# Attention, two feed-forward blocks, and where the low parts of the weights' pieces are made

## The chip, the cores and the metric

The kernel runs on one core of a Trainium2 chip. The metric is the device time of one execution in microseconds (us). The core has TensorE (matrix products, PE in the profile; PEld is its weight load), VectorE (DVE), ScalarE (ACT), GpSimd (POOL) and the queue of SyncE (SP), from which all DMAs of this kernel are issued. The engines run in parallel, each through its own program in order, and meet at semaphores.

## The reference

```python
# attention: B, H, S, D = 4, 8, 576, 64; only the 32 largest scores of each row count
scores = scale * np.matmul(q, k.transpose(0, 1, 3, 2))
kth = np.partition(scores, -top_k, axis=-1)[..., -top_k:-top_k + 1]
scores = np.where(scores >= kth, scores, -1000000000.0)
attn = softmax(scores); x = np.matmul(attn, v)        # as 2304 tokens x 512
# first feed-forward: 512 -> 2048 -> 512
h = x @ w_in
x = (h * (1.0 / (1.0 + np.exp(-1.702 * h)))) @ w_out
# second: 512 -> 1024 (twice) -> 1024 -> 512
a = x @ w1; b = x @ w2
out = ((a * b) @ w3) @ w_out
```

(The softmax is written out in the reference; it adds 1e-9 to the sum.)

## The kernel before

**Tiles and slots.** The 2304 tokens are eight chunks of 288. Each chunk has 18 attention tiles of up to 128 rows by 576 scores (144 tiles in all). Every engine's program is a sequence of slots, one per tile, numbered here by `slot.at()`; in one slot an engine works on several tiles at different stages. For slot t:

- TensorE transposes the probabilities of tile t-4 (L630), makes the scores of tile t+2 (L616), runs up to four units of the feed-forward products (L702) and multiplies probabilities by values (L661).
- VectorE finds the 32 largest scores in seven passes, the four maxima L965, L979, L973, L985 and the three replacements L970, L982, L976. In slot t it starts with L965 of tile t; the order is: stage 0 of tile t, stage 4 of tile t-1, one or two gates (L1000), stages 1 and 5, `invert` of tile t-3 (L993), `low_xt` in about every second slot (L1012), a gate, stage 2 (L973), stage 6 of tile t-1 (L985), stage 3 (L976), a gate.
- GpSimd: `add_eps` of t-3 (L1203), `subtract_penalty` of t-2 (L1186), low parts of the gates (L1222), `normalise` of t-3 (L1211), `scale_edges` of t-1 (L1194).
- ScalarE: `penalise` of t-2 (L801), evacuations of TensorE's products (L864, L865 and others), high parts of gates (L877), `high_xt`, `copy_probs` (L819), `copy_scores` (L790), `exponentials` of t-2 (L810).

**The split of the weights.** Products are made in float16: every operand is written as a high part and a low part (what the rounding of the high part left), and three products are added. The weights arrive as 28 pieces of 128x1024 float32: 8 of `w_in`, 8 of `w_out`, and 12 of the second block (w1, w2 and the product w3 w_out, which the kernel makes itself); the last 12 are stored back to HBM in split form and loaded again for every chunk. Piece i belongs to slot 16+i (`SPLIT_SLOTS`). SyncE loads it into one of two buffers of `stage` in its slot 15+i, when the low part of piece i-2 has been made. At the end of ScalarE's slot 16+i `high_piece` scales the piece into float16 (L907) and scales the raw piece in place as well (L908). At the end of GpSimd's slot 16+i `low_piece` subtracts the one from the other (L1226):

```python
def low_piece(i):                       # GpSimd
    pool.wait_ge(piece_high, 2 * (i + 1))
    pool.tensor_tensor(piece_place(i, 1), piece_source(i), piece_place(i, 0), ALU.subtract
                       ).then_inc(piece_low[i % 2], 1)
```

For i from 16 on SyncE stores the split piece in slot 17+i (two DMAs), and `high_piece` of piece i waits for the stores of piece i-2, since the split buffers are two as well. Before the pieces' slots and in the first of them VectorE also looks for the peaks of the weights (L1016), from which the scales come. The slots with the gates of the first chunk are 23 to 28, those of the second start at 41; slots 29 to 32 have no products of the feed-forward, 33 to 37 have those of `w_out`.

**Order.** All orders are written out by hand; nothing is planned at run time. TensorE's first use of `w_in` waits for pieces 0 to 3 in slot 23, that of `w_out` for pieces 8 and 9 in slot 33. In slot 45 SyncE waits until all 12 stored pieces are in HBM and loads the first six units of the second block, which TensorE uses from slot 46.

Of the kernel before, what the change touches and what calls it, by code (L numbers as in the profile page):

```python
# [8 lines left out]
ALU = mybir.AluOpType  # L9
AXIS = mybir.AxisListType  # L10
ACT = mybir.ActivationFunctionType
# [70 lines left out]
SPLIT_SLOTS = {16 + i: i for i in range(28)}  # L82
FIRST_LOAD_SLOT = 45
PIECES = 8
# [178 lines left out]
def build(nc, q_in, k_in, v_in, w_in_d, w_out_d, w1_d, w2_d, w3t_d, wo2_d, out_d, wx_d, w3o_d):  # L263
# [142 lines left out]
    def piece_source(i):  # L406

        if i < 2 * PIECES or second_piece(i)[0] == 2:
            flat = stage[:, i % 2, :]
            return flat if i < 2 * PIECES else flat.rearrange("p (u k j) -> p u k j", u=2, k=KD)  # L410
        return stage[:, i % 2, :].rearrange("p (k u j) -> p u k j", u=2, k=KD)
# [7 lines left out]
    def piece_scale(i):  # L419

        index = i // PIECES + 1 if i < 2 * PIECES else second_piece(i)[0] + 3
        return scale[:, index:index + 1]

    with nc.Block() as block:
# [357 lines left out]
        def _(act):  # L782
# [112 lines left out]
            def high_piece(i):  # L895
                act.wait_ge(piece_loaded[i % 2], 16 * (i // 2 + 1))
                if i == 0:
                    act.wait_ge(w_scaled, 1)
                if i == PIECES:

                    act.wait_ge(product_done, WBLK)
                if i == 2 * PIECES:
                    act.wait_ge(second_scaled, 1)
                if i >= 2 * PIECES:

                    wait(act, piece_stored[i % 2], 2 * 16 * ((i - 2 * PIECES) // 2))
                act.activation(piece_place(i, 0), piece_source(i), ACT.Copy, scale=piece_scale(i)).then_inc(piece_high, 1)  # L907
                act.activation(piece_source(i), piece_source(i), ACT.Copy, scale=piece_scale(i)  # L908
                               ).then_inc(piece_high, 1)

            def step(chunk):
                for slot in slots(chunk):
# [39 lines left out]
        def _(dve):  # L952

            def search(t, stage):

                if not t.exists():
                    return
                tops = top[:, t.ring(4), :]
                row = sc[:, t.ring(RING), :]
                rest = wk[:, t.ring(2), :]  # L960
                if stage == 0:

                    wait(dve, exp_done, t.count(-3))
                    wait_alone(dve, s_copied, t.count(1), passed_dve)
                    nc.vector.max(tops[:, 0:8], row).then_inc(search_a, 1)  # L965
                elif stage == 1:

                    wait(dve, search_b, t.count(-3, 3))
                    wait_alone(dve, search_a, t.count(1, 4), passed_dve)
                    nc.vector.match_replace(rest, tops[:, 0:8], row, FLOOR).then_inc(search_a, 1)  # L970
                elif stage == 2:
                    wait_alone(dve, search_a, t.count(2, 4), passed_dve)
                    nc.vector.max(tops[:, 8:16], rest).then_inc(search_a, 1)  # L973
                elif stage == 3:
                    wait_alone(dve, search_a, t.count(3, 4), passed_dve)
                    nc.vector.match_replace(rest, tops[:, 8:16], rest, FLOOR).then_inc(search_a, 1)  # L976
                elif stage == 4:
                    wait_alone(dve, search_a, t.count(4, 4), passed_dve)
                    nc.vector.max(tops[:, 16:24], rest).then_inc(search_b, 1)  # L979
                elif stage == 5:  # L980
                    wait_alone(dve, search_b, t.count(1, 3), passed_dve)
                    nc.vector.match_replace(rest, tops[:, 16:24], rest, FLOOR).then_inc(search_b, 1)  # L982
                else:
                    wait_alone(dve, search_b, t.count(2, 3), passed_dve)
                    nc.vector.max(tops[:, 24:32], rest).then_inc(search_b, 1)  # L985
# [76 lines left out]
            def make_scales(which, first, n):  # L1062
# [19 lines left out]
                else:  # L1082
                    chain(nc.vector.scalar_tensor_tensor(w_all[:, :], down[:, 3:4], 1.0 / AB_SCALE, down[:, 4:5],
                                                         ALU.mult, ALU.mult))
                    nc.vector.tensor_tensor(w_all[:, :], w_all[:, :], down[:, 5:6], ALU.mult).then_inc(second_scaled, 1)

            def peak_x2(c):

                wait_alone(dve, x2_copied, c.count(KD, KD), passed_dve)
                nc.vector.tensor_reduce(x2_peak[:, 0:1], x2s[:, :, :].rearrange("p k n -> p (k n)"), AXIS.X, ALU.max,  # L1090
                                        apply_absolute_value=True).then_inc(x2_peaked, 1)
                wait_alone(dve, x2_peaked, c.count(1, 1), passed_dve)
                nc.vector.tensor_scalar(diag[:, 0, :], ident[:, :], x2_peak[:, 0:1], None, ALU.mult
                                        ).then_inc(x2_diag_set, 1)
# [25 lines left out]
            def step(chunk):  # L1120
                for slot in slots(chunk):
                    new, old = slot, slot.next(-1)
                    start = slot.at()
                    units, before = units_in(slot), units_in(slot.next(-1))
                    peak_for, scale_for, low_for = (period_at(slot, i) for i in (X2_SPREAD - 1, X2_SPREAD, X2_SPREAD + 2))
                    if low_for is not None:
                        low_x2(low_for)
                    search(new, 0)
                    search(old, 4)
                    for u in before[1:-1]:  # L1130
                        gate(u)
                    search(new, 1)
                    search(old, 5)
                    invert(slot.next(-3))
                    low_xt(slot.next(-5))
                    if scale_for is not None:
                        scale_x2(scale_for)
                    if start == V_SCALE_SLOT:
                        read_peaks(0, 0, 1)
                        make_scales(0, 0, 1)  # L1140
                    if start == W_SCALE_SLOT:
                        read_peaks(1, 1, 2)
                        make_scales(1, 1, 2)
                    if start == SECOND_SCALE_SLOT:
                        read_peaks(2, 3, 3)
                        make_scales(2, 3, 3)
                    for u in before[-1:]:
                        gate(u)
                    search(new, 2)
                    search(old, 6)  # L1150
                    if peak_for is not None:
                        peak_x2(peak_for)
                    search(new, 3)
                    for u in units[:-1][:1]:
                        gate(u)
                    if start in (1, 2, 3):
                        see_v(start)
                    if start == V_SCALE_SLOT - 1:
                        dve.wait_ge(peaks_found, 4)
                        set_diagonals([(0, 0, 4)])  # L1160
                    if start in W_PEAK_SLOTS:
                        see_weight(W_PEAK_SLOTS[start])
                    if start == W_SCALE_SLOT - 1:
                        dve.wait_ge(peaks_found, 12)
                        set_diagonals([(1, 4, 4), (2, 8, 4)])
                    if start in W1_PEAK_SLOTS:
                        see_second(W1_PEAK_SLOTS[start])
                    if start in W3O_PEAK_SLOTS:
                        see_product(W3O_PEAK_SLOTS[start])
                    if start == SECOND_SCALE_SLOT - 1:  # L1170
                        dve.wait_ge(second_found, 4)
                        dve.wait_ge(w3o_seen, WBLK)
                        set_diagonals([(3, 12, 2), (4, 14, 2), (5, 16, 8)])
# [6 lines left out]
        def _(pool):  # L1180
# [40 lines left out]
                    high, low, signal = abp[0][:, u.i, :], abp[1][:, u.i, :], ab_low  # L1221
                pool.tensor_tensor(low, gf[:, u.ring, :], high, ALU.subtract).then_inc(signal, 1)  # L1222

            def low_piece(i):
                pool.wait_ge(piece_high, 2 * (i + 1))
                pool.tensor_tensor(piece_place(i, 1), piece_source(i), piece_place(i, 0), ALU.subtract  # L1226
                                   ).then_inc(piece_low[i % 2], 1)

            def step(chunk):
                for slot in slots(chunk):  # L1230
                    before = units_in(slot.next(-1))
                    add_eps(slot.next(-3))
                    subtract_penalty(slot.next(-2))
                    for u in before[:-1]:
                        low_gate(u)
                    normalise(slot.next(-3))
                    for u in before[-1:]:
                        low_gate(u)
                    scale_edges(slot.next(-1))
                    if slot.at() in SPLIT_SLOTS:  # L1240
                        low_piece(SPLIT_SLOTS[slot.at()])

            pool.memset(ones[:, :], 1.0).then_inc(ones_set, 1)
            pool.memset(vn[0:P - KR, KB, :], 0.0).then_inc(zeros_set, 1)
# [34 lines left out]
```

## Time and profile before

| | |
|---|---|
| median of three runs | 1186.43 us (1185.82 to 1186.81) |
| the profiled execution | 1186.13 us, of which the span from first to last instruction is 1184.3 us |
| TensorE busy | 1061.7 us, 90% of the span |
| VectorE busy | 905.8 us, 76% |
| ScalarE busy | 701.7 us, 59% |
| GpSimd busy | 586.9 us, 50% |
| mean granted TensorE clock | 0.965 of full |
| GpSimd's subtraction of pieces, L1226 | 28 instructions, 2.13 us each |
| ScalarE's two scalings of pieces, L907 and L908 | 28 each, 1.13 to 1.14 us each |

Busy shares are means over the span. The profile also gives for each engine what ended its idle time, and the chain of work that ended last; both can be asked for a window of the span. In a row of the timeline the recorded time of an operation of VectorE or ScalarE reaches a little into the next one.

### The profile page before, as it was taken

How to read it: one execution, taken by the hardware profiler on the slowest of the kernel's cores; microseconds unless marked ns; L12 is line 12 of the kernel's file. 1: busy time of each engine (PE TensorE's matmuls, PEld its weight loads, DVE VectorE, ACT ScalarE, POOL GpSimd, SP SyncE). 2: the span in 40 equal slices, each digit the busy share in tenths (PEclk: the TensorE clock that was granted, in tenths of full speed). 3: DMA queues.
4: the chain of work that ended last, by engine and by line, in shares of the span. 5: the costliest groups of instructions: out<-in, count | busy, mean ns of one | idle time of the engine just before them, and what ended most of it. 6: DMA issues, size and time to landing. Idle time of an engine off the chain costs nothing.

```text
span 1184.3 us, 27642 instructions
## 1 busy us (share of the span) xinstructions
PE 1061.7 (90%) x9452; PEld 759.8 (64%) x9452; DVE 905.8 (76%) x1979; ACT 701.7 (59%) x1450; POOL 586.9 (50%) x806
## 2 busy tenths in 40 slices
PE   2497888578789999999999998999999999999979
PEld 0243446356557776777677776777677767877757
DVE  4999998977799859987898789976997799413010
ACT  2354678867796549654875577555865586435112
POOL 1333467766686427643675356543763475404001
PEclk9999989769789999999999999999999999999989
DMA  9953432437443132442123142603140304033145
GB/s 295 390 169 107 124 128 72 114 109 211 161 139 111 54 83 70 125 101 84 50 81 84 46 108 58 169 21 115 28 136 3 92 17 120 11 91 89 55 128 144
DMA packets 63472, 127.15 MB, mean 107 GB/s; under 512 B 5728, under 2 KB 22624, under 8 KB 61536
## 3 DMA queue, kind: packets, MB, share of 16 engines
q1 hardware_dynamic: 63328, 125.33, 35.7%
q8 instruction: 78, 1.28, 0.5%
q14 instruction: 66, 0.54, 0.2%
HBM read 112.20 MB, written 13.11 MB: 106 GB/s over the span
## 4 chain that ended last, share of the span: by engine, by line
PE 55%; DVE 17%; issue 11%; POOL 10%; ACT 3%; DMA 2%; SPq 1%; DVEq 0%; ACTq 0%; POOLq 0%
PE ff_ps L702 42%; PE x_T_ps L661 5%; PE probs_T_ps L630 4%; PE scores_ps L616 4%; DVE peaks L1016 3%; POOL scores L1186 2%; POOL piece_split L1226 2%; DVE top L973 2%; DVE search L982 2%; DVE search L976 2%; DVE top L965 2%; DVE search L970 2%; POOL scores L1211 1%; DMA out<-y_out 1%; POOL w_out_low L1226 1%
## 5 line engine op out<-in xcount | busy, mean ns | idle before, releaser
L1186 POOL TENSOR_TENSOR scores<-scores,penalty 128x576 f32<-128x576 f32 x144 | 204.5, 1420 | 133.5 <-ACT penalty L801 125.6
L702 PE MATMUL ff_ps<-x_high,w_ring 128*128 128x288 f16 x1024 | 196.1, 288 | 6.9 <-DVE x_low L1117 6.9
L630 PE MATMUL probs_T_ps<-identity,scores 128*128 128x128 f32 x720 | 114.8, 293 | 55.9 <-POOL scores L1211 52.9
L801 ACT ACTIVATE penalty<-scores,edges 128x576 f32<-128x576 f32 x144 | 111.6, 775 | 86.7 <-POOL edges L1194 84.5
L702 PE MATMUL ff_ps<-x_T_high,w_in_high 128*128 128x288 f16 x512 | 149.3, 292 | 7.8 <-ACT gate L865 3.9
L702 PE MATMUL ff_ps<-x_T_low,w_in_high 128*128 128x288 f16 x512 | 148.7, 290 | 0.0
L702 PE MATMUL ff_ps<-x_T_high,w_in_low 128*128 128x288 f16 x512 | 148.7, 290 | 0.0
L702 PE MATMUL ff_ps<-g_high,w_out_high 128*128 128x288 f16 x512 | 147.7, 288 | 0.0
L702 PE MATMUL ff_ps<-g_low,w_out_high 128*128 128x288 f16 x512 | 147.4, 288 | 0.0
L702 PE MATMUL ff_ps<-g_high,w_out_low 128*128 128x288 f16 x512 | 147.4, 288 | 0.0
L702 PE MATMUL ff_ps<-x_low,w_ring 128*128 128x288 f16 x512 | 147.2, 288 | 0.0
L1211 POOL TENSOR_SCALAR scores<-scores,inverse_total 128x576 f32<-128x576 f32 x144 | 111.3, 773 | 58.2 <-DVE inverse_total L993 57.0
L810 ACT ACTIVATE scores<-scores,edges 128x576 f32<-128x576 f32 x144 | 111.4, 774 | 48.4 <-POOL scores L1186 47.9
L630 PEld LDWEIGHTS probs_T_ps<-identity,scores 128*128 128x128 f32 x720 | 84.3, 148 | 81.1 <-POOL scores L1211 65.7
L1222 POOL TENSOR_TENSOR g_low<-gate,g_high 128x288 f16<-128x288 f32 x128 | 103.5, 819 | 61.2 <-ACT g_high L877 60.8
L661 PE MATMUL x_T_ps<-probs_T,v_rows 128*64 128x128 f32 (+1 forms) x1920 | 113.0, 270 | 22.6 <-DVE x_T_low L1012 10.9
L616 PE MATMUL scores_ps<-keys,queries 64*64 64x288 f32 (+1 forms) x1280 | 112.6, 459 | 20.9 <-DMA keys<-k_T 11.2
L702 PEld LDWEIGHTS ff_ps<-x_high,w_ring 128*128 128x128 f16 x1024 | 100.5, 98 | 47.8 <-issue 21.5
L661 PEld LDWEIGHTS x_T_ps<-probs_T,v_rows 128*64 128x64 f32 x1920 | 95.4, 147 | 48.6 <-issue 48.6
L819 ACT ACTIVATE probs_T<-probs_T_ps 128x640 f32<-128x640 f32 x144 | 101.0, 701 | 33.7 <-PE probs_T_ps L630 32.6
L965 DVE MAX8 top<-scores 128x8 f32<-128x576 f32 x144 | 107.9, 750 | 2.0 <-issue 2.0
L973 DVE MAX8 top<-search 128x8 f32<-128x576 f32 x144 | 107.7, 748 | 0.2
(88 smaller groups left out, 2203.8 us busy)
## 6 DMA issues: line engine op xcount, KB each, us to landing
w_ring<-second_weights SPq DMA_DIRECT2D x192, 256.0 KB, 2.7
queries<-q_T SPq DMA_DIRECT2D x32, 288.0 KB, 4.5
keys<-k_T SPq DMA_DIRECT2D x16, 576.0 KB, 8.2
second_weights<-piece_split SPq DMA_DIRECT2D x24, 256.0 KB, 4.4
out<-y_out SPq DMA_DIRECT2D x32, 144.0 KB, 1.8
v_rows<-v_rows_in SPq DMA_DIRECT2D x8, 512.0 KB, 4.1
w_T<-w_T_in SPq DMA_DIRECT2D x1, 4096.0 KB, 38.3
whole_weight<-w_in SPq DMA_DIRECT2D x2, 2048.0 KB, 14.5
```

The source lines that it names most:

```text
L616: last = nc.tensor.matmul(ps[col:col + queries.stop - queries.start, half, 0:HALF], qx[rows, t.g, i, queries], kx[rows, t.g, i, half * HAL ...
L630: last = nc.tensor.transpose(ptp[:, j * P:(j + 1) * P], row[:, min(j * P, S - P):min((j + 1) * P, S)], ident[:, :])
L661: last = nc.tensor.matmul(xq[odd * D:(odd + 1) * D, cols], vn[:, j, first:first + D], pt[:, tile.ring(2), j * P + queries.start:j * P + qu ...
L702: last = nc.tensor.matmul(out, stationary[i], moving[j], start=first and n == 0, stop=last_one and n == 2)
L801: act.activation(pen[:, :], sc[:, t.ring(RING), :], ACT.Relu, bias=thr[:, r:r + 1], scale=-PENALTY).then_inc(pen_done, 1)
L810: act.activation(row, row, ACT.Exp, bias=negm[:, r:r + 1], scale=SCALE, accum_out=total[:, r:r + 1]).then_inc(exp_done, 1)
L819: act.activation(pt[:, t.ring(2), :], ptp[:, 0:PADDED], ACT.Copy).then_inc(pt_copied, 1)
L965: nc.vector.max(tops[:, 0:8], row).then_inc(search_a, 1)
L973: nc.vector.max(tops[:, 8:16], rest).then_inc(search_a, 1)
L1186: pool.tensor_tensor(row, row, pen[:, :], ALU.subtract).then_inc(masked_done, 1)
L1211: pool.tensor_scalar(row, row, rinv[:, r:r + 1], 1.0, ALU.mult, ALU.mult).then_inc(norm_done, 1)
L1222: pool.tensor_tensor(low, gf[:, u.ring, :], high, ALU.subtract).then_inc(signal, 1)
```

## The change

ScalarE no longer scales the raw piece in place, and `piece_high` counts one per piece. GpSimd's `low_piece` goes. VectorE makes the low part in one step from the raw piece: raw times scale, minus the high part, stored as float16. It does so one slot later than GpSimd did, in the middle of slot 17+i, between stage 2 of its own tile and stage 6 of the tile before. For pieces 16 to 27 the buffer has an order of four axes, and the low part is made in two instructions of 128x512; for pieces 0 to 15 in one of 128x1024. What SyncE, TensorE and ScalarE wait for keeps its names and counts.

```diff
                 act.activation(piece_place(i, 0), piece_source(i), ACT.Copy, scale=piece_scale(i)).then_inc(piece_high, 1)
-                act.activation(piece_source(i), piece_source(i), ACT.Copy, scale=piece_scale(i)
-                               ).then_inc(piece_high, 1)
...
+            def low_piece(i):
+
+                dve.wait_ge(piece_high, i + 1)
+                low, source, high = piece_place(i, 1), piece_source(i), piece_place(i, 0)
+                for u in range(2) if i >= 2 * PIECES else [None]:
+                    view = (lambda a: a) if u is None else (lambda a: a[:, u, :, :])
+                    last = nc.vector.scalar_tensor_tensor(view(low), view(source), piece_scale(i), view(high),
+                                                          ALU.mult, ALU.subtract)
+                last.then_inc(piece_low[i % 2], 1)
...
                     search(new, 2)
+                    if slot.next(-1).at() in SPLIT_SLOTS:
+                        low_piece(SPLIT_SLOTS[slot.next(-1).at()])
                     search(old, 6)
...
-            def low_piece(i):
-                pool.wait_ge(piece_high, 2 * (i + 1))
-                pool.tensor_tensor(piece_place(i, 1), piece_source(i), piece_place(i, 0), ALU.subtract
-                                   ).then_inc(piece_low[i % 2], 1)
...
-                    if slot.at() in SPLIT_SLOTS:
-                        low_piece(SPLIT_SLOTS[slot.at()])
```

## Rows read from the trace of the kernel before

**Rows 1.** The page: busy time of each engine over the whole span.
```profile
PE 1061.7 (90%) x9452; PEld 759.8 (64%) x9452; DVE 905.8 (76%) x1979; ACT 701.7 (59%) x1450; POOL 586.9 (50%) x806
```

**Rows 2.** Windows cut at slot starts: busy (instructions) per engine, clock, DMA share, GB/s.
```profile
135.65:174.87 39.22, 30.72 (x202) 16.15 (x201) 38.51 (x76) 28.67 (x45) 25.17 (x28) 0.91 0.46 155
174.87:227.09 52.22, 41.07 (x344) 29.19 (x344) 47.06 (x101) 45.21 (x94) 39.26 (x44) 0.89 0.36 95
227.09:310.51 83.42, 60.84 (x532) 42.35 (x533) 61.44 (x140) 59.30 (x95) 57.00 (x64) 0.77 0.49 146
310.51:346.15 35.64, 31.54 (x257) 21.84 (x255) 31.20 (x65) 31.08 (x62) 26.48 (x28) 0.84 0.39 130
346.15:410.00 63.85, 63.76 (x615) 47.06 (x615) 57.78 (x133) 42.72 (x92) 37.60 (x59) 1.00 0.37 110
```

**Rows 3.** Waits in slots 29 to 40: waiter <- cause, total us, times, longest.
```profile
DVE inverse_total L993 <- POOL total_eps L1203: 22.0, 12, 2.1
...
POOL piece_split L1226 <- ACT piece L908: 17.8, 8, 2.6
```

**Rows 4.** Timeline over one slot: start us, us, engine, line, [idle before <-releaser].
```profile
258.94 0.16 DVE L993 RECIPROCAL inverse_total<-total_eps 128x1 f32<-128x1 f32 x1 [1.79 <-POOL total_eps L1203]
...
258.99 1.41 POOL L1186 TENSOR_TENSOR scores<-scores,penalty 128x576 f32<-128x576 f32 x1
...
263.46 2.14 POOL L1226 TENSOR_TENSOR piece_split<-piece,piece_split 128x1024 f16<-128x1024 f32 x1 [2.18 <-ACT piece L908]
...
260.43 0.78 ACT L810 ACTIVATE scores<-scores,edges 128x576 f32<-128x576 f32 x1 [2.24 <-POOL scores L1186]
...
261.21 1.13 ACT L907 ACTIVATE piece_split<-piece,scale 128x1024 f16<-128x1024 f32 x1
262.25 1.13 ACT L908 ACTIVATE piece<-piece,scale 128x1024 f32<-128x1024 f32 x1
```

**Rows 5.** VectorE operations with two SBUF inputs: by line, then by window.
```profile
L1117 DVE SCALAR_TENSOR_TENSOR x_low<-x_out,x_scale,x_high x8: 1404/1407/1948, 336.7 to 1143.0; 128x1152 f16<-128x1152 f32 x8
...
L1000 DVE SCALAR_TENSOR_TENSOR gate<-tanh,gate x128: 431/452/2102, 180.9 to 1079.7; 128x288 f32<-128x288 f32 x128
...
L1000 DVE SCALAR_TENSOR_TENSOR gate<-tanh,gate 128x288 f32<-128x288 f32 x87 | 50.1, 582 | 0.0
...
L1000 DVE SCALAR_TENSOR_TENSOR gate<-tanh,gate 128x288 f32<-128x288 f32 x16 | 13.9, 875 | 0.7 <-ACT gate L865 0.7
...
L1000 DVE SCALAR_TENSOR_TENSOR gate<-tanh,gate 128x288 f32<-128x288 f32 x10 | 7.0, 698 | 0.4 <-ACT gate L865 0.4
```

**Rows 6.** Timeline: a gate of VectorE beside a piece subtraction of GpSimd.
```profile
211.44 2.13 POOL L1226 TENSOR_TENSOR w_out_low<-piece,w_out_high 128x1024 f16<-128x1024 f32 x1 [1.72 <-ACT piece L908]
...
211.79 2.10 DVE L1000 SCALAR_TENSOR_TENSOR gate<-tanh,gate 128x288 f32<-128x288 f32 x1
```

**Rows 7.** Timeline in slot 18, where VectorE runs without a gap.
```profile
145.82 0.75 DVE L973 MAX8 top<-search 128x8 f32<-128x576 f32 x1
146.49 0.74 DVE L985 MAX8 top<-search 128x8 f32<-128x576 f32 x1
...
145.75 0.75 POOL L1211 TENSOR_SCALAR scores<-scores,inverse_total 128x576 f32<-128x576 f32 x1 [1.71 <-DVE inverse_total L993]
```

**Rows 8.** Timeline in slot 45, a slot with gates and no piece.
```profile
350.20 0.75 DVE L973 MAX8 top<-search 128x8 f32<-128x576 f32 x1
...
350.60 0.73 POOL L1222 TENSOR_TENSOR g_low<-gate,g_high 128x288 f16<-128x288 f32 x1 [0.63 <-ACT g_high L877]
```

**Rows 9.** DMA issues, slots 29 to 44: count, KB, median us to landing.
```profile
second_weights<-piece_split SPq DMA_DIRECT2D x24, 256.0 KB, 4.4
piece<-w SPq DMA_DIRECT2D x8, 512.0 KB, 4.0
...
keys<-k_T SPq DMA_DIRECT2D x2, 576.0 KB, 9.3
```

**Rows 10.** Window over five TensorE slots (33 to 37); columns as in rows 2.
```profile
254.21:289.80 35.59, 35.59 (x313) 25.50 (x313) 25.91 (x59) 25.66 (x43) 23.24 (x26) 0.91 0.65 183
```

## The prediction

> **What bounds the kernel now.** I read the page first, then windows cut at slot starts, then the waits and the timeline inside them. On the page TensorE looks like the bound [rows 1], but that is a mean. From slot 45 on (346 us) it is busy 63.76 of 63.85 us at the full clock [rows 2]; nothing done to pieces touches that part, and whenever slot 45 starts earlier or later, the end moves by as much. The pieces lie in slots 16 to 44, and there TensorE has gaps. The reader is to see three kinds of stretch.
>
> In slots 17 to 22 VectorE works 38.51 of 39.22 us [rows 2]: VectorE bounds. In slots 29 to 40 it is idle 22.0 of 83.42 us, always before `invert`, for GpSimd's `add_eps` [rows 2, 3]. Why is seen in one slot [rows 4]: subtraction of the penalty 258.99 to 260.40, exponentials from 260.43, first scaling 261.21, second 262.25, then only, at 263.46, GpSimd's piece (2.13), and behind it in GpSimd's queue the `add_eps` and the subtraction of the next slot. That is a ring through two engines: 1.41 + 0.78 + 1.04 + 1.13 + 2.13 and handovers, 6.95 us per slot. GpSimd waits 17.8 us there for the second scaling [rows 3]. In slots 23 to 28 and 41 to 44 the ring and VectorE (with gates) both press.
>
> **What it removes.** L908 and L1226 both lie on that ring: 1.0 + 2.13 us per slot. What is left of it, some 3.8 us, is below any other engine's slot, so the wait before `invert` goes whole. In slots 17 to 22 they hid behind VectorE and give back only VectorE's 0.7 us of idle time [rows 2].
>
> **What it adds: the price of one low part.** The trace has the same operation on other tiles: L1117, 128x1152, 1.405 us; and L1000, 128x288, 0.44 undisturbed [rows 5]. Recorded times reach 0.08 into the next operation (L973 lasts 0.75, the next starts 0.67 later [rows 7]), so they cost 1.33 and 0.36, or 1.12 ns per element between them. A piece of 1024 costs 1.33 - 0.14 = 1.19; two of 512 cost 2 x 0.61 = 1.23. Bounds: 1024/1152 of 1.405, which is 1.25, above, and the slope alone, 1.15, below. In all 16 x 1.19 + 12 x 1.23 = 33.8 us of new work for VectorE.
>
> **The wait beside it.** A gate of VectorE that met GpSimd's L1226 took 2.10 us, until just after that ended: started at 211.79, GpSimd's work over at 213.57, then 0.3 more [rows 6]. L1117 once took 1.948 [rows 5]. Maxima, with one large input, keep 0.75 beside GpSimd's work [rows 7, 8]. So an operation of VectorE with two SBUF inputs waits for GpSimd's whole instruction. The Trainium skill says the same (page "SBUF — State Buffer", section "Who interferes with whom"): a VectorE instruction with two SBUF inputs and a GpSimd one that reads SBUF exclude each other, whoever starts first. By that rule, which these rows bear out, moving work between the two is no full relief, since GpSimd is blocked for each new 1.2 us as well. What it costs depends on the position. The gates now lose less: L1226 is what they met longest. Their excess was 16 x (0.875 - 0.44) = 7.0 us in slots 23 to 28 and 10 x (0.698 - 0.44) = 2.6 in 41 to 44; in slots without pieces they average 0.582, an excess of 0.14 [rows 5]. A low part in a slot without gates starts when L973 ends. In slot 18 that is 146.49, and `normalise` runs 145.75 to about 146.5 [rows 7]: it meets nothing; without the 0.25 of `low_xt` it waits 0.25. In a slot with gates it would start at 350.87 and meet a low gate that runs 350.60 to 351.31 [rows 8]: 0.44. Bounds: 0 and a whole subtraction, 1.41.
>
> **The sum, by stretches.** VectorE sets all of them now, so a stretch is its busy time (less 0.08 to 0.09 for each idle gap that goes, since the recorded tail is then overlapped), less the old excess of the gates, plus low parts and new waits:
>
> - Slots 17 to 22: 39.22 - 0.7 + 6 x 1.19 + 3 x 0.25 = 46.4, so **+7.2**.
> - Slots 23 to 28: 47.06 - 0.3 - 7.0 + 6 x 1.19 = 46.9; gates 16 x 0.14 = 2.2, low parts 6 x 0.44 = 2.6, and 1.0, an estimate for the last gate meeting GpSimd's work that the low part held up: 52.7 against 52.22, **+0.5**.
> - Slots 29 to 40: 61.44 - 12 x 0.09 + 4 x 1.19 + 8 x 1.23 = 75.0, and 5 slots without `low_xt` at 0.25: 76.2 against 83.42, **-7.2**.
> - Slots 41 to 44: 31.20 - 0.3 - 2.6 - (1.948 - 1.405) + 4 x 1.23 = 32.7; gates 1.4, low parts 1.8, last gates 0.3: 36.2 against 35.64, **+0.5**.
> - DMAs: the buffer comes free about 5 us later against ScalarE's next use. A low part ends at about 4.85 us of VectorE's slot (two maxima 1.34, two replacements 1.62, `invert` and half a `low_xt` 0.2, L973 0.67, the part itself), and ScalarE's `high_piece` of that buffer would come 2.55 into the next slot: 4.0 us apart in a slot of 6.3; the load lands in 4.0, a store in 4.4 [rows 9], issued about 0.9 later. So ScalarE waits some 1.3 us in the later slots, before it would start `penalise` anyway (0.7 to spare): free. Where keys (9.3 us [rows 9]) stand ahead in the queue it isn't, the subtraction slides onto a low part, and half of 1.41 is lost: **+0.7**, once.
>
> TensorE in slots 33 to 37 runs without a gap, 35.59 us, partly at the lower clock [rows 10], where VectorE would now want 5 x 6.3 = 31.5. It can start 2.5 us earlier than VectorE's slot 33, since its transposes wait only for `normalise` of slot 32, so it ends some 1.6 late in slot 38, and only `low_xt` behind it minds, from 2.5 on. I cost it at nothing; without that cover it is 1 to 4 us.
>
> Sum: +7.2 + 0.5 - 7.2 + 0.5 + 0.7 = +1.7 us, on 1186.13 gives 1187.8; the profiled execution lies 0.3 below the median, so **1188.1 us**. A trade: what the ring loses in the middle VectorE has paid at the start.
>
> **The rivals.**
>
> *Slower: low parts meet subtractions.* If ScalarE falls behind (late loads, gates), `penalise` and with it the subtraction of the penalty slide from the start of VectorE's slot to its middle, where the low part stands. Then it waits 0.7 on average in 22 slots (23 to 44), 15.4 instead of the 1.25 + 2.6 + 1.8 + 1.0 + 0.3 = 7.0 counted: +8.4, 1196.5. Against it: where VectorE bounds, ScalarE is busy 59.30 us in slots 29 to 40 [rows 2] less 12 x 1.04, so 47 of 76. The result turns slower from (6.95 + 0.7) / 22 = 0.35 us of wait per piece on. The rule of the Trainium skill's SBUF page named above is what would do it.
>
> *Faster: relief is worth more.* With GpSimd's 2.13 us gone from the gate slots, gates and low parts could fall between its instructions: -2.2 - 2.6 - 1.0 - 1.4 - 1.8 - 0.3, and no DMA term: -10 at most; half of it, -5, is the likely form, 1183; the clock (0.77 in the middle, 0.84 in 41 to 44 [rows 2]) could add 2 us, as TensorE has shorter gaps before slot 44.
>
> *TensorE takes over in slots 33 to 37.* Its 35.59 us [rows 10] are not shortened and VectorE waits in `low_xt`: up to +4, 1192.
>
> *The new order does nothing in the middle*, because another wait takes the ring's place (`invert` still late). Then slots 29 to 40 gain nothing: +7.2, 1195. Only ScalarE's chain could do that, and it has lost 1.04 itself.
>
> **Chances.** The forecast, an even trade within 4 us: 0.50. Faster by relief: 0.20. Low parts meeting subtractions: 0.15. TensorE in the middle: 0.09. No gain in the middle: 0.06. A measurement tells 0.2% (2.4 us) from no change: faster below 1184.1, slower above 1188.8. The first case, centred at 1188.1, gives about 0.09 faster, 0.33 same, 0.08 and more slower; with the others 0.26 faster, 0.37 same, 0.37 slower. Range: 1180 (relief with the clock) to 1197 (collisions everywhere).
>
> **What would show it.** Low parts of 1.27 us recorded undisturbed; slots 17 to 22 taking 46 us with VectorE without a gap; slots 29 to 40 taking 76, with no wait before `invert`; slot 45 starting near 348. Wrong would be: low parts at 2 us or more; VectorE idle behind ScalarE's `high_piece` (then the DMAs are the new ring); or TensorE gapless from slot 33 to 41. The second block's first weights come 3 us later against slot 44; a wait of TensorE for `w_ring` there would be a miss of mine.

## The result, and the profile after

| | before | changed |
|---|---|---|
| median | 1187.33 us (20 runs) | 1183.04 us (20 runs) |
| ratio | | 0.9963, 95% interval 0.9953 to 0.9973 |
| profiled execution | 1186.13 us, span 1184.3 | 1183.63 us, span 1181.8 |

The change makes the kernel 4.3 us (0.4%) faster by the medians, clear of the scatter. I had forecast 1.7 us slower. Nearly all of what follows happens before slot 45, so first the windows cut at the starts of VectorE's slots 17, 23, 29, 41 and 45, as in [rows 2]:

```profile
136.31:182.13 45.82, 32.06 (x210) 17.02 (x212) 45.82 (x83) 23.83 (x41) 13.99 (x24) 0.86 0.40 126
182.13:231.93 49.80, 40.75 (x352) 29.09 (x352) 49.52 (x108) 39.50 (x87) 31.79 (x40) 0.91 0.35 94
231.93:310.30 78.37, 57.06 (x528) 41.44 (x528) 76.92 (x160) 49.41 (x84) 31.55 (x48) 0.83 0.54 160
310.30:344.97 34.67, 31.81 (x274) 21.93 (x274) 34.53 (x74) 26.97 (x59) 18.98 (x25) 0.92 0.41 133
```

The reader is to see the third group of numbers after the comma, VectorE's busy time: 45.82 of 45.82, 49.52 of 49.80, 76.92 of 78.37, 34.53 of 34.67. VectorE now sets all four stretches, as forecast. GpSimd fell from 57.00 to 31.55 us in slots 29 to 40. Against [rows 2] the stretches changed by +6.60, -2.42, -5.05 and -0.97 us. The waits in slots 29 to 40, to be held against [rows 3], VectorE's first and ScalarE's second:

```profile
DVE piece_split L1091 <- ACT piece_split L907: 1.4, 1, 1.4
```

```profile
ACT piece_split L907 <- DMA second_weights<-piece_split: 13.7, 5, 6.0
ACT penalty L801 <- POOL edges L1204: 13.0, 10, 2.1
```

The 22.0 us before `invert` are gone. What VectorE still waits for is one high part, and ScalarE's row says why that was late: it waited for the stores of the split pieces. The new operation by its line (number, shortest, median and longest ns):

```profile
L1091 DVE SCALAR_TENSOR_TENSOR piece_split<-piece,scale,piece_split x24: 727/741/1246, 260.5 to 342.1; 128x512 f16<-128x512 f32 x24
L1091 DVE SCALAR_TENSOR_TENSOR w_in_low<-piece,scale,w_in_high x8: 1258/1265/1344, 139.8 to 193.1; 128x1024 f16<-128x1024 f32 x8
L1091 DVE SCALAR_TENSOR_TENSOR w_out_low<-piece,scale,w_out_high x8: 1257/1262/1803, 200.7 to 254.4; 128x1024 f16<-128x1024 f32 x8
```

The whole piece was priced right (1.27 recorded). Two halves take 0.66 us each instead of 0.61, as their recorded 0.74 less 0.08 shows. And most low parts meet little of GpSimd's: of the 16 whole pieces two took 1.80 and 1.78 (slots 28 and 26) and four 0.08 more than the others; of the 24 halves three took 1.22 to 1.25. The gates, which in [rows 5] averaged 0.875 and 0.698 us in slots 23 to 28 and 41 to 44, by window:

```profile
L998 DVE SCALAR_TENSOR_TENSOR gate<-tanh,gate 128x288 f32<-128x288 f32 x16 | 8.3, 521 | 0.0
```

```profile
L998 DVE SCALAR_TENSOR_TENSOR gate<-tanh,gate 128x288 f32<-128x288 f32 x10 | 5.3, 532 | 0.0
```

They are below even the 0.582 of the slots without pieces. Last, TensorE, by the start of its transposes of slot 45, in the changed kernel and then in the one before:

```profile
341.49 0.76 PE L630 MATMUL probs_T_ps<-identity,scores 128*128 128x128 f32 x5
```

```profile
346.00 0.77 PE L630 MATMUL probs_T_ps<-identity,scores 128*128 128x128 f32 x5
```

The same of slot 46, changed and before:

```profile
350.75 0.71 PE L630 MATMUL probs_T_ps<-identity,scores 128*128 128x128 f32 x5
```

```profile
353.50 0.71 PE L630 MATMUL probs_T_ps<-identity,scores 128*128 128x128 f32 x5
```

TensorE's slot 45 is 4.5 us earlier (5.2 when counted from VectorE's slot 17, which in this execution came 0.66 us later), while VectorE's slot 45 is only 1.2 earlier (344.97 against 346.15; 1.8 counted in the same way). Its granted clock in slots 41 to 44 was 0.92 instead of 0.84. From slot 45 on TensorE bounds, and in slots 49 and 50, where VectorE had waited for it, VectorE makes that lead up. Of the 5.2 us TensorE gives 1.8 back before its slot 46, by this wait in its window 330 to 352:

```profile
PE ff_ps L702 <- ACT gate L865: 1.9, 1, 1.9
```

What is left in TensorE's slot 46 (2.75 and the 0.66 of the start, 3.4 us) is what both engines keep from then on.

### The profile page after: what moved, and what is told of

It is laid out like the page before. It is cut to its first block, busy times and chain, and to the rows that moved or that the text cites. A ratio compares the mean times of both kernels' runs of the same rounds, so it can differ in the third digit from the quotient of the medians.

```text
span 1181.8 us, 27626 instructions
## 1 busy us (share of the span) xinstructions
PE 1058.8 (90%) x9452; PEld 758.5 (64%) x9452; DVE 934.8 (79%) x2019; ACT 676.9 (57%) x1422; POOL 533.6 (45%) x778
## 4 chain that ended last, share of the span: by engine, by line
PE 56%; DVE 26%; issue 11%; DMA 4%; ACT 2%; SPq 1%; POOL 1%; DVEq 0%; ACTq 0%; POOLq 0%
PE ff_ps L702 42%; PE x_T_ps L661 5%; PE probs_T_ps L630 4%; PE scores_ps L616 4%; DVE peaks L1014 3%; DVE search L980 3%; DVE search L974 3%; DVE top L971 3%; DVE top L963 3%; DVE search L968 2%; DVE top L983 2%; DMA out<-y_out 2%; DVE gate L998 1%; DMA v_first_quarter<-v_rows_in 1%; DMA second_weights<-piece_split 1%
## 5 line engine op out<-in xcount | busy, mean ns | idle before, releaser
L1221 POOL TENSOR_SCALAR scores<-scores,inverse_total 128x576 f32<-128x576 f32 x144 | 113.8, 791 | 86.3 <-DVE inverse_total L991 85.0
L1232 POOL TENSOR_TENSOR g_low<-gate,g_high 128x288 f16<-128x288 f32 x128 | 106.7, 842 | 66.5 <-ACT g_high L877 66.0
L661 PE MATMUL x_T_ps<-probs_T,v_rows 128*64 128x128 f32 (+1 forms) x1920 | 112.5, 269 | 25.0 <-DVE x_T_low L1010 13.7
L616 PE MATMUL scores_ps<-keys,queries 64*64 64x288 f32 (+1 forms) x1280 | 112.1, 457 | 21.4 <-DMA keys<-k_T 11.5
L971 DVE MAX8 top<-search 128x8 f32<-128x576 f32 x144 | 107.6, 747 | 0.0
```

The lines of the kernel that those rows point to most:

```text
L616: last = nc.tensor.matmul(ps[col:col + queries.stop - queries.start, half, 0:HALF], qx[rows, t.g, i, queries], kx[rows, t.g, i, half * HAL ...
L661: last = nc.tensor.matmul(xq[odd * D:(odd + 1) * D, cols], vn[:, j, first:first + D], pt[:, tile.ring(2), j * P + queries.start:j * P + qu ...
L1221: pool.tensor_scalar(row, row, rinv[:, r:r + 1], 1.0, ALU.mult, ALU.mult).then_inc(norm_done, 1)
```

## The experiments

To compare the runs I take from each trace the start of VectorE's first maximum in each slot and its distance to the same in the kernel before, set to zero at slot 17 (slot 16 where the edit acts there). In e6 and e9 slots 17 to 22 hold one low part more, 1.2 us of what stands under slot 23. By slot 53 all is settled. The column of the medians is each run's median less that of the kernel before, measured beside it; the last one is their ratio.

| run | slot 23 | 29 | 41 | 45 | 53 | by medians | ratio, 95% interval |
|---|---|---|---|---|---|---|---|
| changed kernel | +6.6 | +4.2 | -0.9 | -1.8 | -3.4 | -4.3 | 0.9963, 0.9953 to 0.9973 |
| e1_early_only | +6.6 | +5.1 | +5.1 | +5.2 | +5.2 | +6.7 | 1.0061, 1.0045 to 1.0078 |
| e2_late_only | 0.0 | -2.6 | -8.6 | -9.3 | -10.8 | -7.6 | 0.9939, 0.9923 to 0.9954 |
| e3_no_scaling | -0.8 | -3.9 | -13.6 | -16.9 | -16.9 | -16.9 | 0.9862, 0.9842 to 0.9883 |
| e4_scaling_kept | +6.4 | +3.7 | -1.4 | -3.5 | -5.1 | -5.4 | 0.9957, 0.9943 to 0.997 |
| e5_pool_slot_later | +1.2 | -0.9 | -6.4 | -6.4 | -5.7 | -7.7 | 0.9941, 0.9928 to 0.9954 |
| e6_low_at_slot_start | +9.9 | +6.7 | +9.5 | +10.0 | +8.4 | +8.2 | 1.0064, 1.0051 to 1.0077 |
| e7_store_first | +6.6 | +5.2 | -1.4 | -2.7 | -4.3 | -4.3 | 0.9959, 0.9946 to 0.9973 |
| e8_changed_again | +6.6 | +4.2 | -1.0 | -1.9 | -3.4 | -3.5 | 0.9965, 0.9953 to 0.9978 |
| e9_start_whole_only | +9.9 | +6.5 | -1.0 | -2.0 | -3.5 | -2.4 | 0.9974, 0.9964 to 0.9985 |
| e10_mixed | 0.0 | -1.1 | -9.1 | -10.9 | -12.4 | -12.9 | 0.9889, 0.9871 to 0.9906 |
| e11_late_again | +0.3 | -1.1 | -6.3 | -8.0 | -9.6 | -8.1 | 0.9921, 0.9905 to 0.9937 |
| e12_pool_mid_slot | -0.8 | -3.9 | -11.4 | -13.3 | -11.1 | -11.5 | 0.9899, 0.9883 to 0.9914 |

My theory after the result was the balance: a loss in slots 17 to 22, where VectorE bounds, and a gain in 23 to 44, where the ring did. The rival: the gain has nothing to do with that division.

**One part of the pieces alone.** Which pieces go the new way is decided by their number; the rest keep ScalarE's second scaling and GpSimd's subtraction, and the count in `piece_high` follows.

```diff
+def on_gpsimd(i):
+    return i >= 6            # e1; i < 6 in e2 and e11
...
+                if on_gpsimd(i):
+                    act.activation(piece_source(i), piece_source(i), ACT.Copy, scale=piece_scale(i)
+                                   ).then_inc(piece_high, 1)
...
-                    if slot.next(-1).at() in SPLIT_SLOTS:
+                    if slot.next(-1).at() in SPLIT_SLOTS and not on_gpsimd(SPLIT_SLOTS[slot.next(-1).at()]):
```

> VectorE makes the low parts of pieces 0 to 5 alone (its slots 17 to 22); for pieces 6 to 27 ScalarE's second scaling and GpSimd's subtraction are as before. Theory of the balance (in slots 17 to 22 VectorE bounds, and what it is given there goes through to the end): those six slots take 6.6 us more, as in the changed kernel, and nothing is given back: 5 to 7 us slower than before, near 1193. Rival, that the delay is taken up by the 2.5 us of VectorE's waits in slots 23 and 24: 2 to 4 us slower.

> The other part: pieces 0 to 5 stay with ScalarE's two scalings and GpSimd's subtraction, VectorE makes the low parts of pieces 6 to 27. Balance: the changed kernel's gain without its 6.6 us of loss in slots 17 to 22, so 10 to 11 us faster than before, near 1177. Rival, that the early loss is absorbed by later waits: 5 to 7 us faster. If the gain of the changed kernel came from somewhere else than slots 23 to 44 (the load at the start, the clock): about as the changed kernel, 4 us faster.

> The run with VectorE on pieces 6 to 27 alone, again. Its first trace was 11.25 us ahead at slot 53 and gave back 4 us at slots 77, 96 and 132, where ScalarE waited up to 8 us for a store of the output. If that is systematic, the median is again near 1180 and the trace gives back at the same slots; if it is scatter, the places move.

The first six pieces alone cost 6.7 us by the medians; of the 6.6 us that slots 17 to 22 lose, 1.5 are taken up by slots 23 to 28 and nothing afterwards. The other 22 pieces alone gain 7.6 and, in the repetition, 8.1 us. That is less than the 10 to 11 that the balance wanted and more than its rival's 5 to 7; at slot 53 the traces have 10.8 and 9.6. The division is shown in sign: one part of the change costs 5 to 7, the other gives 8 to 11. The sizes do not add up exactly: by the traces at slot 53 +5.2 - 10.8 = -5.6 against -3.4, by the medians -0.9 against -4.3. What stood at slot 53 is in part given back later: the two traces of this kernel lose 4.2 and 3.6 us between slots 53 and 140, in slots 95 and 131 in both (1.3 to 1.6 us each), in slot 77 (1.0) in the first and in 103 and 104 (1.4 each) in the second. The profile shows waits of ScalarE for the store of an output row there, 35.1 us in five instances in the first trace and 33.1 in seven in the second; the kernel before has such waits too, 33.2 us in six. I have no experiment on why they reach TensorE here and not there; that stays open.

**One half of the work alone.** e3 has GpSimd in its old place and leaves ScalarE's second scaling out, so that GpSimd subtracts from the unscaled piece. e4 lets VectorE subtract and keeps the scaling (the factor on VectorE is 1.0).

```diff
# e3, from the kernel before
-                act.activation(piece_source(i), piece_source(i), ACT.Copy, scale=piece_scale(i)
-                               ).then_inc(piece_high, 1)
# e4, from the changed kernel
+                act.activation(piece_source(i), piece_source(i), ACT.Copy, scale=piece_scale(i)
+                               ).then_inc(piece_high, 1)
...
-                    last = nc.vector.scalar_tensor_tensor(view(low), view(source), piece_scale(i), view(high),
+                    last = nc.vector.scalar_tensor_tensor(view(low), view(source), 1.0, view(high),
```

> GpSimd subtracts all pieces, in its old place, but ScalarE does not scale the raw piece in place; what is subtracted from is therefore the unscaled piece, so the low parts of the weights are other numbers. The scaling's share of the ring by itself. If the ring ScalarE to GpSimd sets slots 29 to 40, each becomes 1.04 us shorter (6.95 to 5.9) as far as TensorE lets it (gapless in slots 33 to 37): 7 to 9 us there, 2 to 4 in the slots with gates, none in slots 17 to 22: 9 to 13 us faster than before. Rival, that GpSimd's 2.13 us and its exclusion of VectorE's gates are what counts: 2 to 5 us faster.

> VectorE makes all low parts as in the changed kernel, but ScalarE keeps the scaling in place (VectorE multiplies the scaled piece by 1.0). The other half by itself. If ScalarE has room in the slots without gates (busy 47 of 76 us), it costs there nothing, and up to 0.5 us in each of nine slots with gates: 1 to 4 us slower than the changed kernel, so 0 to 3 us faster than before. Rival, that ScalarE is the bound behind VectorE (it waited 13.7 us for stores in the changed kernel): 6 us or more slower than the changed kernel.

e3 gains 16.9 us, more than I expected and four times what the whole change does. Its windows of slots 17 to 22 and 29 to 40:

```profile
135.41:173.83 38.42, 30.14 (x204) 15.84 (x203) 38.42 (x77) 23.81 (x41) 25.86 (x29) 0.94 0.46 158
...
222.94:296.68 73.74, 58.82 (x532) 40.81 (x533) 61.41 (x140) 48.59 (x83) 56.36 (x63) 0.78 0.53 164
```

83.42 has become 73.74: 0.8 us per slot off a ring from which 1.04 was taken, and VectorE's 38.5 us at the start are untouched. In e4 the same scaling, kept, costs nothing that can be told (-5.4 against -4.3 us). So ScalarE's 1.04 us were dear only because of where they stood, between the exponentials and GpSimd's queue. That refutes, for ScalarE, the idea that any engine's busy time is the price here: my own expectation of 1 to 4 us for e4 was of that kind. (e3 works with other low parts than the kernel; that this leaves its times alone is assumed.)

**The ring opened, the work kept.** The kernel before, with GpSimd's piece one slot later, at the end of the slot (e5) or before `normalise` (e12):

```diff
# e5; in e12 the two added lines stand before normalise(slot.next(-3))
                     scale_edges(slot.next(-1))
-                    if slot.at() in SPLIT_SLOTS:
-                        low_piece(SPLIT_SLOTS[slot.at()])
+                    if slot.next(-1).at() in SPLIT_SLOTS:
+                        low_piece(SPLIT_SLOTS[slot.next(-1).at()])
```

> The kernel before with one edit: GpSimd's low_piece of piece i comes at the end of its slot 17+i instead of 16+i. Both scalings and the 2.13 us subtraction stay; only what it waits for has been ready for a slot, so the ring subtraction, exponentials, two scalings, piece is open. If the ring was the cost and not the work, slots 29 to 40 fall from 6.95 to what VectorE (5.0) and TensorE (35.6 us for slots 33 to 37) allow: 15 to 18 us there, 5 to 8 in the slots with gates: 17 to 25 us faster than before, like the run without the scaling or better. Rival, that GpSimd's 2.13 us themselves (with VectorE's gates waiting behind them) are the cost: 0 to 5 us faster.

> GpSimd's piece a slot later, but before normalise instead of at the slot's end. In the run at the slot's end the ring was open, and a new one set slots 36 to 40: ScalarE waited 14.2 us for stores of the split pieces. Here the piece is made 1 to 3 us earlier, so the stores land earlier. DMA ring theory: 2 to 6 us faster than that run, 1174 to 1178. Rival, that normalise behind the piece comes late for TensorE: equal or slower.

e5 gained 7.7 us, less than half of what I expected, and more than the rival allowed. Five slots of VectorE fell to 4.88 us, its own work without any wait, but every second one from 34 on took 7 to 10.5. ScalarE's waits between 227 and 350 us:

```profile
ACT piece_split L907 <- DMA second_weights<-piece_split: 14.2, 4, 4.8
ACT scores L810 <- POOL scores L1186: 3.5, 9, 0.9
ACT w_out_high L907 <- DMA piece<-w_out: 2.6, 2, 2.0
```

The old ring was replaced by another, through the two split buffers: low part, store, high part of the piece after next. VectorE meets it as a wait for `x_T_high`, which stands behind `high_piece` in ScalarE's queue (8.6 us in slots 29 to 40; another 8.0 us it still waits before `invert`). e12 makes the piece earlier in the slot; ScalarE's waits for the stores fall from 14.2 to 7.8 us and the time by 3.8 us more (medians 1179.8 and 1175.67, each against its own runs of the kernel before). Not all of that is the stores: at slot 53 e12 is 5.4 us ahead of e5, and 2.0 of them arise before slot 23, where `high_piece` of e5 waits for loads (5.6 us) and no piece is stored. Both do all of the kernel's work. e12 is clearly faster than the changed kernel; e5's interval and the changed kernel's just touch.

**The position on VectorE.** e6 moves the low part from the middle of the slot to its start; e9 does so for pieces 0 to 15 alone, which are one instruction.

```diff
# e6
+                    if slot.next(-1).at() in SPLIT_SLOTS:
+                        low_piece(SPLIT_SLOTS[slot.next(-1).at()])
                     if low_for is not None:
                         low_x2(low_for)
...
                     search(new, 2)
-                    if slot.next(-1).at() in SPLIT_SLOTS:
-                        low_piece(SPLIT_SLOTS[slot.next(-1).at()])
                     search(old, 6)
```

> The changed kernel with VectorE's low part at the start of slot 17+i instead of its middle. The piece's buffer comes free 3.5 us earlier, so ScalarE's 13.7 us of waiting for the stores and VectorE's 1.45 us in slot 37 go; against it, the low part now stands where GpSimd's subtraction of the penalty starts (0.3 us into the slot): it starts first and delays that by about 1 us, which only ScalarE notices. DMA theory: 1 to 3 us faster than the changed kernel. Exclusion theory (the position decides): 3 us or more slower than the changed kernel, since subtraction and low part meet in every slot.

> VectorE's low part at the slot's start for pieces 0 to 15, which are one instruction, and in the middle, as in the changed kernel, for pieces 16 to 27, which are two. In the run with all at the start the second half waited 1.34 us behind GpSimd's subtraction, which had got in between the halves, and the first half or a whole piece waited only in slots 18 and 22. Theory, that it is the gap between the two instructions that costs: only those two waits (1.15 us each) remain, so 1 to 4 us slower than the changed kernel, at 1185 to 1188. Rival, that the start of the slot is a bad place for any low part (VectorE holds up GpSimd's subtraction by 0.8 us in every slot): over half of the 12 us of the run with all at the start, 1190 or more.

e6 is 12.5 us slower than the changed kernel by the two distances to before, with no wait of VectorE for any other engine's result that explains it: in slots 29 to 40 it is busy 86.17 of 86.17 us. The timeline of e6 (VectorE, then GpSimd) shows where the time is:

```profile
258.77 2.54 DVE L1091 SCALAR_TENSOR_TENSOR piece_split<-piece,scale,piece_split 128x512 f16<-128x512 f32 x2
```

```profile
259.30 1.48 POOL L1196 TENSOR_TENSOR scores<-scores,penalty 128x576 f32<-128x576 f32 x1 [0.59 <-ACT penalty L801]
```

```profile
246.17 1.27 DVE L1091 SCALAR_TENSOR_TENSOR w_out_low<-piece,scale,w_out_high 128x1024 f16<-128x1024 f32 x1
```

```profile
246.70 2.01 POOL L1196 TENSOR_TENSOR scores<-scores,penalty 128x576 f32<-128x576 f32 x1 [0.59 <-ACT penalty L801]
```

The two halves take 2.54 us together instead of 1.4. GpSimd's subtraction becomes ready 0.53 us into the first half; when that ends it goes in between, and the second half, started at 259.43, ends only after the subtraction has (260.78): it takes 1.88 us instead of 0.74. Slots 29 to 40 take 7.8 us more than in the changed kernel.

Such a wait meets 11 of the 12 pieces in halves. A whole piece keeps its turn, as in the second pair of rows: in nine of the slots 19 to 31 the 1.27 us piece holds the subtraction up instead (recorded up to 2.01 us rather than 1.41), and VectorE loses nothing. Only in slots 18 and 22, where the subtraction started 0.06 us first, did a whole piece wait. The Trainium skill has the rule behind it (page "SBUF — State Buffer", section "SBUF: two separate sides"): whichever of the two starts first keeps the shared ports for its whole instruction. The trace agrees, and shows that "whole instruction" is the point: the first half did not keep them for the second.

e9 bears it out: with the halves back in the middle, two whole pieces (slots 18 and 22) wait 1.15 us each, and that is all that the start of the slot costs. By slot 41 they are made up: slots 23 to 28 take 1.0 us less than in the changed kernel and slots 36 and 37 1.2 less, with ScalarE waiting 10.9 us for stores instead of 13.7. At slot 53 e9 stands where the changed kernel does (-3.5 and -3.4). By the medians it is 1.9 us slower than the changed kernel (-2.4 against -4.3) or 1.1 (against e8's -3.5), with intervals that overlap: at the lower end of the 1 to 4 expected, or nothing. The theory of a bad place for any low part wanted 6 or more and is refuted.

**Stores before loads**, and **the changed kernel again**:

```diff
# e7: SyncE, slot `at`
+                    if at is not None and at - 1 in SPLIT_SLOTS and SPLIT_SLOTS[at - 1] >= 2 * PIECES:
+                        store_piece(SPLIT_SLOTS[at - 1])
                     if at is not None and at + 1 in SPLIT_SLOTS:
                         load_piece(SPLIT_SLOTS[at + 1])
-                    if at is not None and at - 1 in SPLIT_SLOTS and SPLIT_SLOTS[at - 1] >= 2 * PIECES:
-                        store_piece(SPLIT_SLOTS[at - 1])
```

> The changed kernel with SyncE issuing the stores of piece i before the load of piece i+2 (both wait for the same low part). ScalarE's waits for the stores, up to 6.0 us in five slots, become 0.4 us shorter each, and its loads 1 us later. If they matter only in slot 37, nothing that can be told: within 1 us of the changed kernel. If DMAs are a new ring in slots 33 to 44: 3 us or more either way.

> The changed kernel itself, beside these, to have its time on the same chip: 4 us faster than before by its medians. In its trace I look whether the 1 to 2 us that its first trace gave back after slot 53 come again at the same places; if they move, they are scatter of the clock and of DMAs.

In e7 ScalarE waits for loads instead (8.6 us, four times) and VectorE's 1.45 us in slot 37 are gone, but the time, 4.3 us below before, cannot be told from e8's 3.5. By the traces at slot 53 e7 is 0.9 us ahead of both. Which of the two is issued first matters by no more than that in the changed kernel. e8's trace repeats the first one slot by slot within 0.2 us up to slot 53. After it the first gives back 2.0 us up to slot 140 and e8 0.6. Most places are the same (slots 81, 99, 113 and 117, 0.3 to 0.6 us each), so they are no scatter of this kernel; what differs is slot 77 (1.1 us) and slot 104 (0.5), lost in the first alone, and slot 95 (0.3), in e8 alone.

**The parts together.** e10 takes each piece the way that its slot can best bear: 0 to 5 as before, 6 to 15 on GpSimd a slot later, 16 to 27 on VectorE.

```diff
# e10; on_gpsimd(i) is i < 16, and ScalarE scales those pieces in place
+                    if slot.at() in SPLIT_SLOTS and SPLIT_SLOTS[slot.at()] < 6:
+                        low_piece_pool(SPLIT_SLOTS[slot.at()])
+                    if slot.next(-1).at() in SPLIT_SLOTS and 6 <= SPLIT_SLOTS[slot.next(-1).at()] < 2 * PIECES:
+                        low_piece_pool(SPLIT_SLOTS[slot.next(-1).at()])
```

> The pieces by what bounds their slots: 0 to 5 as before (GpSimd, same slot), 6 to 15 on GpSimd a slot later (ring open), 16 to 27 on VectorE in the middle of the slot. From the slot tables of the runs with parts alone: about 0 at slot 23, -5 to -7 over slots 24 to 32, -4 over 33 to 44, -1.5 after: 11 to 14 us faster than before, 1174 to 1177. If the parts do not add, because a store or TensorE takes over, 7 to 8 us faster like the two best exact ones so far.

1174.2 us, 12.9 below before and in the middle of what was expected. Its windows of slots 17 to 22 and 29 to 40:

```profile
136.31:175.53 39.22, 30.80 (x202) 16.18 (x201) 38.51 (x76) 28.67 (x45) 25.38 (x29) 0.92 0.46 155
...
226.68:302.06 75.38, 57.56 (x537) 40.18 (x536) 72.62 (x157) 53.51 (x88) 42.06 (x54) 0.79 0.60 174
```

It has the lowest median of the kernels that do all the work. Its advantage over e12, 0.9889 against 0.9899, is within both intervals.

## Why the prediction was wrong

Two steps failed. The waits beside GpSimd that I put on top of the two stretches with gates were to take 9.3 us and took 4.5. And the sum ended at VectorE's slot 45, where TensorE's lead, which carries over to the end, was larger by 1.55 us. With the first put right the forecast would have been a gain.

**What bounds, and what is removed: right.** The ring set slots 29 to 40, and all of the 22.0 us of waiting before `invert` went. e3 and e5 show the ring from two other sides.

**Slots 17 to 22: right.** +7.2 forecast, +6.6 measured, VectorE without a gap; e1 shows that this is a loss that goes through to the end, all but 1.5 us. The 0.6 us too much are mostly the three waits behind `normalise`, put at 0.25 each and measured at 0.08. I had taken the overlap of the records for the wait, and the wait was shorter each time: in slot 17 the low part starts 0.28 us before `normalise` ends and takes 0.08 longer, in slot 26 it overlaps a low gate by 0.70 and takes 0.52 longer, in slot 32 of e6 1.34 and 1.14.

**Slots 23 to 28 and 41 to 44: the terms that failed.** I had +0.5 and +0.5; measured are -2.4 and -1.0. The stretches' own work was right (46.9 and 32.7, with halves at 0.66 rather than 0.61 some 33.1); the waits put on top were not: 5.8 and 3.5 us forecast, 2.9 and 1.6 by difference. The low parts were to meet a low gate for 0.44 us in each slot, from a row of slot 45 [rows 8]. In fact the low part starts just as GpSimd's `normalise` ends in six of the ten slots; in four it waits, 0.5 us each. In four of the six that is no chance: the gate before L971 holds `normalise` up, both start when it ends, and L971 takes 0.67 us and `normalise` 0.75 (in slot 25 the low part starts at 200.67, `normalise` ends at 200.69). The low gate behind it is what waits, on GpSimd. The gates were to keep an excess of 0.14 and have 0.08 to 0.09. The rest of the forecast, 1.0 and 0.3 for last gates, was an estimate without a row, and there was nothing there. This was the rival "relief is worth more", to which I gave 0.20: 4.4 us where its likely form had 5. That the median came out at its 1183 is luck in part: the other misses (-0.6 us at the start, +1.45 in slots 29 to 40, -1.55 after slot 45) nearly cancel.

**Slots 29 to 40: right sign, 2.1 us too much.** -7.2 forecast, -5.05 measured. Of it 0.7 is the price of the halves (eight pieces at 1.32 instead of 1.23). The DMA term belongs here too: 0.7 forecast, once, for keys ahead in the queue. It came in slots 36 to 38 (6.7, 7.75 and 7.07 us; other slots took 6.3 to 6.5), behind stores and not keys. ScalarE waited for the split pieces' stores until 286.58, six us, and the subtraction slid onto the low part of slot 38, as the mechanism had it, with `normalise` behind it getting in between the two halves there (0.5 us), but also with VectorE's own wait of 1.45 and three slots instead of one:

```profile
286.58 1.15 ACT L907 ACTIVATE piece_split<-piece,scale 128x1024 f16<-128x1024 f32 x1 [6.04 <-DMA second_weights<-piece_split]
```

```profile
287.77 1.42 DVE L1091 SCALAR_TENSOR_TENSOR piece_split<-piece,scale,piece_split 128x512 f16<-128x512 f32 x2 [1.45 <-ACT piece_split L907]
```

TensorE, costed at nothing in slots 33 to 37, was not late enough to bound; that was right. (The terms that I listed for the end of a low part, 4.85 us into the slot, add up to 5.0; it ended at 4.8 to 4.9. Nothing hangs on it.)

**After slot 45: missing.** The sum stopped at VectorE's slot 45 and took the rest as shifted by as much. That "whenever slot 45 starts earlier or later, the end moves by as much" is not so for VectorE's slot 45. What carries over is TensorE's lead: its slot 45 started 5.2 us earlier, its slot 46 3.4. In every trace both engines are at slot 53 as far from the kernel before as TensorE was at its slot 46 (within 0.2 us: +5.2 in e1, -16.9 in e3, -5.9 in e5, -11.1 in e12, +8.4 in e6). All runs with VectorE on the late pieces show this 1.5 to 1.6 between slots 45 and 53; of those without, e1 and e3 show none, and e5 and e12 lose 0.7 and 2.2 there, since VectorE was ahead of TensorE. The page's clock digits and [rows 2] had it (0.84 in 41 to 44, and TensorE's gaps there). I named 2 us for the clock in the rival and left them out of the sum. That the lower clock in slots 41 to 44 is the cause, and not only TensorE's shorter gaps, was not separated.

**Added up:** +6.6 - 2.4 - 5.05 - 1.0 - 1.55 = -3.4 us, against +7.2 + 0.5 - 7.2 + 0.5 + 0.7 = +1.7. The medians say -4.3; where the last microsecond lies is open. The two profiled executions, 2.5 us apart from end to end, do not show it, and executions of one kernel lie up to 9 us apart. The largest term of the miss, 4.4 us, is the waits beside GpSimd that I put on top of the two stretches with gates; TensorE's 1.55 and 0.6 at the start go the same way, and the stores in slots 36 to 38 went against them.

**The rival of collisions** did not happen in the changed kernel, but it is real: e6 is that rival, at 8.2 us slower than before, when the low part stands 3.5 us earlier. The 0.15 I gave it was for the wrong place in the slot; and I had not seen that two instructions pay it where one does not (11 of 12 pieces in halves, 2 of 16 whole ones in e6). In the changed kernel itself a GpSimd instruction got in between the halves twice, in slots 38 and 44, for 0.5 us each.

## What to carry to other kernels

Look for rings before adding up work: 28 operations of 1 us between two engines that wait for each other cost 17 us here, and the same operations off the ring cost nothing; the cheapest cure was to do the consumer one slot later, early in that slot (11.5 us), not to move it to another engine (4.3 us). If work is moved to an engine, split the pieces by what bounds in their slots. And carry the sum to the engine that bounds the rest, not to the one whose slots are being counted.

## What the runs showed of the hardware

A VectorE instruction with two SBUF inputs and a GpSimd instruction kept each other out where they met, instruction by instruction: two back-to-back halves of 0.66 us let a waiting GpSimd instruction of 1.41 us in between and became 2.46 us, while one of 1.19 us did not. What VectorE's instruction lost was 0.18 to 0.20 us less than the overlap of the two records (0.28, 0.70 and 1.34 us of overlap cost 0.08, 0.52 and 1.14). A GpSimd row that was held up is recorded with the wait in it (2.01 us for a 1.41 us subtraction), when it became ready during the VectorE instruction.
